# Attention and dense stages on one core: row sums guarded by tensor-tensor addition, evictions and transposes reordered

## The edit

In attention, the addition of 1e-9 becomes a tensor-tensor addition with a tile set once to 1e-9, and VectorE waits for its first two memsets. ScalarE's two accumulator evictions a pair move one step earlier, behind that step's rounding and ahead of its exponential. In dense, the four transposed chunks of the next group are made in two halves at two places; the eviction of o_ps comes behind the first g_hi of the new group; and the first slice of w_out is split ahead of the first rows.

```diff
+        tiny = sb("tiny", [P, TILES])
...
             def body(p, r, first=False, second=False, last=False):
                 for i in range(TILES):
-                    if i == 2 and not first:
+                    round_hi(p, r, STEPS[i][0], first)
+                    if i == 1 and not first:
                         evac(p - 1, 1, second)
-                    if i == 7:
+                    if i == 6:
                         evac(p, 0, first)
-                    round_hi(p, r, STEPS[i][0], first)
                     if not last:
                         exp(p + 1, 1 - r, i)
...
-                nc.vector.tensor_scalar(guarded[:], row_sum[r][:], 1e-9, None, ALU.add).then_inc(norm_step, 1)
+                nc.vector.tensor_tensor(guarded[:], row_sum[r][:], tiny[:], ALU.add).then_inc(norm_step, 1)
...
+            nc.vector.memset(tiny[:], 1e-9)
             nc.vector.memset(zeros[:], 0.0).then_inc(zero_set, 1)
+            dve.wait_ge(zero_set, 1)
...
 # dense, TensorE
-            def turn_y(g, first):
-                pe.wait_ge(gated, g * GT + GT)
-                for c in range(DC):
+            def turn_y(g, first, chunks=range(DC)):
+                if 0 in chunks:
+                    pe.wait_ge(gated, g * GT + GT)
+                for c in chunks:
...
                         if f + 2 == KF:
-                            turn_y(g + 1, False)
+                            turn_y(g + 1, False, (2, 3))
                         up(g + 1, f + 2 - KF, False)
+                    if f + 3 == KF and not last:
+                        turn_y(g + 1, False, (0, 1))
                     down(g, f, first)
...
 # dense, ScalarE
+                    if f == KF - 2 and not last:
+                        split_y(g + 1, (2, 3))
+                    split_g(g, f, first)
                     if f == 0 and not first:
                         evac_o(g - 1)
-                    split_g(g, f, first)
-                    if f == KF - 2 and not last:
-                        split_y(g + 1)
+                    if f == KF - 3 and not last:
+                        split_y(g + 1, (0, 1))
...
+            split_w(0)
             split_y(0)
             read_h(0, 0, True)
-            split_w(0)
...
 # dense, VectorE
                     if f == KF - 2 and not last:
-                        split_y(g + 1)
+                        split_y(g + 1, (2, 3))
                     split_lo(g, f, first)
+                    if f == KF - 3 and not last:
+                        split_y(g + 1, (0, 1))
...
+            split_w(0)
             split_y(0)
-            split_w(0)
```

More of the change, by code:

```diff
@@ L1465, in gate_y, with split_y @@
                 nc.scalar.activation(y_gated[:, i, :], row, ACT.Copy, scale=by).then_inc(gated, 1)
-            def split_y(g):
-                for c in range(DC):
+            def split_y(g, chunks=range(DC)):
+                for c in chunks:
                     act.wait_ge(yt_ready, g * DC + c + 1)
```

## The computation

```python
scores = scale * np.matmul(q_rot, k_rot.transpose(0, 1, 3, 2))
attn = np.exp(scores - np.max(scores, axis=-1, keepdims=True))
attn = attn / (np.sum(attn, axis=-1, keepdims=True) + 1e-09)
x = np.matmul(attn, v)
...
out[mask] = gate_w[mask, None] * (np.maximum(x[mask] @ w1[e], 0.0) @ w2[e])
...
h = y @ w_in
out = (h - np.tanh(h)) @ w_out
```

## The kernel as it stood

| What | Value |
|---|---|
| Median of three runs | 1150.19 us (1147.87 to 1151.51) |
| The profiled execution's own time | 1149.18 us |
| Its span | 1147.4 us, mean granted clock 0.964 |
| TensorE matmul busy | 994.0 us (87%) |
| VectorE busy | 622.2 us (54%) |
| ScalarE busy | 579.8 us (51%) |
| GpSimd busy | 416.0 us (36%) |
| TensorE busy in 120 to 200 us (attention) | 71.26 of 80 us |
| TensorE busy in 860 to 900 us (dense) | 39.14 of 40 us |

### Its profile

How to read it: one execution, slowest core, us unless ns; L and a number is a source line. 1 busy time by engine, 2 the same in 40 slices (tenths; PEclk the granted TensorE clock), 3 DMA queues, 4 the chain that set the end, 5 groups by cost and what they waited for, 6 DMA issues and landing times. The chain is left out here.

```text
span 1147.4 us, 18602 instructions
## 1 busy us (share of the span) xinstructions
PE 994.0 (87%) x5428; PEld 863.2 (75%) x5429; DVE 622.2 (54%) x1210; ACT 579.8 (51%) x1257; POOL 416.0 (36%) x246
## 2 busy tenths in 40 slices
PE   1988988888899108999999994999999999999996
PEld 1777877778788107888888873887988989889895
DVE  4677777777776433111111112776666666666664
ACT  2666666666665523222222223665556665555553
POOL 3988778768720164706975505000000000000000
PEclk9999999999999558999999997999999999999999
DMA  8776676666532165412542106121000000000001
GB/s 233 197 212 169 182 185 164 185 181 165 146 93 90 25 240 211 156 46 91 161 162 98 56 27 186 55 65 47 1 1 27 0 27 0 0 27 0 28 1 28
DMA packets 63077, 113.82 MB, mean 99 GB/s; under 512 B 20032, under 2 KB 24640, under 8 KB 61120
## 3 DMA queue, kind: packets, MB, share of 16 engines
q1 hardware_dynamic: 52352, 92.62, 27.8%
q10 hardware_dynamic: 7808, 11.31, 3.0%
q0 software_dynamic: 2880, 9.44, 2.4%
HBM read 60.58 MB, written 24.41 MB: 74 GB/s over the span
## 5 line engine op out<-in xcount | busy, mean ns | idle before, releaser
L1413 PE MATMUL hd_ps<-y_hi,w_hi 128*128 128x384 f32 x384 | 131.7, 343 | 4.9 <-DVE g_sb L1579 4.6
L601 DVE TENSOR_REDUCE neg_max<-ps 128x1 f32<-128x576 f32 x144 | 108.2, 751 | 40.3 <-PE ps L371 37.7
L1413 PE MATMUL hd_ps<-y_lo,w_hi 128*128 128x384 f32 x384 | 130.0, 339 | 0.0
L1413 PE MATMUL hd_ps<-y_hi,w_lo 128*128 128x384 f32 x384 | 129.8, 338 | 0.0
L1481 ACT ACTIVATE mag<-hd_ps 128x384 f32<-128x384 f32 x96 | 47.2, 492 | 159.8 <-PE hd_ps L1413 156.9
L1431 PE MATMUL o_ps<-w_hi,g_hi 128*128 128x512 f32 x288 | 114.9, 399 | 6.4 <-DVE g_lo L1588 5.7
L617 DVE TENSOR_TENSOR pt_lo<-ps,pt_hi 128x512 fp32r<-128x512 f32 x144 | 98.5, 685 | 39.9 <-ACT pt_hi L534 39.2
L514 ACT ACTIVATE probs<-ps,neg_max 128x576 f32<-128x576 f32 x128 | 95.4, 745 | 46.6 <-DVE neg_max L601 46.3
L1588 DVE TENSOR_TENSOR g_lo<-g_sb,g_hi 128x384 fp32r<-128x384 f32 x96 | 53.5, 557 | 116.8 <-ACT g_hi L1496 116.8
L534 ACT ACTIVATE pt_hi<-ps 128x512 fp32r<-128x512 f32 x144 | 86.8, 603 | 54.3 <-PE ps L418 54.2
L1431 PE MATMUL o_ps<-w_hi,g_lo 128*128 128x512 f32 x288 | 114.1, 396 | 0.0
(11 more groups left out here) (210 smaller groups left out, 2507.2 us busy)
## 6 DMA issues: line engine op xcount, KB each, us to landing
w_stage<-in_w SPq DMA_DIRECT2D x32, 512.0 KB, 3.8
raw_qk<-in_qk SPq DMA_DIRECT2D x14, 1152.0 KB, 6.1
k_hh<-qk_hi SPq DMA_DIRECT2D x64, 144.0 KB, 2.8
k_ll<-qk_lo SPq DMA_DIRECT2D x64, 144.0 KB, 2.9
sorted_rows<-zeros SPq DMA_DIRECT2D x28, 256.0 KB, 6.1
x_row<-sorted_rows ACTq DMA_DIRECT2D x20, 256.0 KB, 2.6
y_rows<-y_row ACTq DMA_DIRECT2D x20, 256.0 KB, 2.1
q_st<-qk_hi SPq DMA_DIRECT2D x32, 144.0 KB, 3.0
```

The lines of the kernel that those rows point to most:

```text
L601: nc.vector.tensor_reduce(neg_max[r][:, i:i + 1], score[(r + i) % 2], AX.X, ALU.max, negate=True).then_inc(max_done, 1)
L1413: op = nc.tensor.matmul(hd_ps[f % 2][:, 0:G], w[:, c, cols], y[:, c, :], start=c == 0 and h == 0, stop=c == DC - 1 and h == 2)
```

## On the chip

Change in run time: -0.46%.

| | Before | After |
|---|---|---|
| Median | 1150.19 us | 1145.68 us (1142.16 to 1147.83, 11 runs) |
| Ratio, 95% interval | 1 | 0.9954, 0.9937 to 0.9971 |
| The profiled execution's own time, span | 1149.18, 1147.4 us | 1145.79, 1144.0 us |
| Mean granted clock | 0.964 | 0.957 |
| Start of dense | 694.04 us | 700.20 us |

The kernel is 4.5 us faster, where 40 us were forecast. In these two traces everything ahead of dense became 6.2 us longer, and dense 9.6 us shorter.

A forecast was written before the change was run, and what follows sets the result against it. TensorE was taken to bound both attention and dense. Savings of 26 us (addition), 11 us (evictions) and 10 us (dense) sum to 47 us, taken as 40 us because of new short waits, giving 1110 us, between 1098 and 1125 us.

The forecast's parts named there:

- A tensor-tensor addition should then take about 0.2 us, and the whole wait goes: Attention: GpSimd holds only the scalar form (2.10 us), so TensorE's pt_lo wait, 1.71 us a pair, goes; 26 us.
- The earlier eviction removes the wait for out_tail: Attention: moving the evictions earlier removes TensorE's wait of 0.74 us a pair; 11 us for 15 pairs.
- Dense, 10 us: Dense: reordered o_ps eviction, split transposed chunks and earlier w_out split remove TensorE waits, 10 us together.
- the named waits: Dense: 0.86 us at each of five boundaries, most of 4.5 us in transposes, about 1.6 of 3.51 us at w_out.
- The slower case: Attention: 2.10 us hold stays, 32 evictions each add 0.87 us to the exponential-to-scores chain; about 1168 us; slower had chance 0.03.
- that slack: Attention: the exponential delayed by the earlier eviction is needed by scores only two steps later, so it has slack.

## Looking back

### Why the prediction missed

The main cause of the small gain is this: the addition of 1e-9 on nine columns, a VectorE instruction that takes 0.16 us where GpSimd is idle, is held until GpSimd's running operation ends, in its tensor-tensor form as in its scalar form. Behind it stands the pt_lo for which TensorE waits, and so this hold sets the pace of attention. The change did not remove it. The change of the form alone measured 1150.1 against 1150.64 us; leaving the addition out of the changed kernel brought 1113.18 us, and only moving it to the end of the pair brought 1114.65 us, against 1145.68 us.

- **"A tensor-tensor addition should then take about 0.2 us, and the whole wait goes"**, 26 us: this step failed. That GpSimd holds the addition was read rightly, and what the hold costs too: leaving out the addition in the kernel before took off 24.7 us. (The wait stood in twelve pairs and not in fifteen, but each of them got 1.83 us shorter and not 1.71, from 21.63 to 19.80 us.) What was wrong is that only the scalar form would be held: the tensor-tensor form is held just as long. The evidence offered was that VectorE's other tensor-tensor operations ran beside GpSimd at their usual length; but every one that runs beside GpSimd's operations reads one operand from PSUM (ps), while the new addition reads both from SBUF. It took 2.57 us and ended with GpSimd's operation. No run changed only the place of an operand.
- **"The earlier eviction removes the wait for out_tail"**, 11 us: the wait did go, but the evictions moved alone made the kernel 4.1 us slower. From TensorE's last value matmul of a pair GpSimd works for 11.0 us before the addition is let go, in the kernel before and after alike. The eviction that TensorE waited for lies inside these 11.0 us, so TensorE only came earlier to its wait for pt_lo and stood there longer, 2.1 in place of 1.7 us. In half of the pairs TensorE's granted clock then stood at 1.2 GHz for about 3 us (eight transposes took 1.91 us in place of 1.04), and such a pair took 22.62 us against 21.91 us of the others. The remaining loss, 21.91 against 21.63 us, comes together with two new waits: ScalarE stands 2.5 us in front of the eviction of the pair's first head, with its next exponential behind it, and the transposes wait 0.38 us for a PSUM buffer. No run separates them. Two waits of one loop were added up as if they were independent. Even without the hold, the early evictions are worth about 3.6 us (1 to 7) and not 11.
- **Dense, 10 us**: the named waits went, and alone the dense part measured 9.1 us (5.6 to 11.7), so the size fits. The waits of the transposes at the group boundaries and of 0.86 us behind the o_ps eviction are gone, and the wait at the start of dense fell from 3.51 to 1.89 us. But a new one of 0.82 us a boundary (1.5 us at the first) appeared where up of the next group waits for g_sb, since ScalarE and VectorE split the first two chunks (920.23 to 921.77 us in one boundary) before they compute it (g_sb ends at 924.05 us, the matmul starts at 924.10 us). All of TensorE's waits in dense fell from 28.7 to 22.0 us, by 6.7 us, while dense became 9.6 us shorter. Part of the rest is the granted clock behind the wait at the start of dense, 0.51 for 2.75 us before and 1.00 after. That part is not in every trace, as with dense alone the clock there was 0.75 and then 0.61 over 5.4 us. The other part is in no row of waits and stays open. That the sum of waits came so near is thus in part luck.
- **The slower case**, in which the hold stays and each eviction puts 0.87 us on the chain from exponential to scores, priced at 1168 us, was half of what happened: the hold stayed, but the evictions cost 4.1 us and not 28, and no row of the kernel after between 120 and 280 us has TensorE waiting for an exponential, so that slack was read rightly. The chance of 0.95 for faster by over 0.3% came true by the dense part alone, and a hold that stays without slow evictions, which is what happened, had no price and no chance in the forecast.

### What to carry to other kernels

When a short VectorE instruction ends at the same moment as a GpSimd instruction, don't infer from instructions with an input in PSUM how one with all operands in SBUF will run. Nor do SBUF operands settle it: the addition of either form was held, and a reciprocal of the same shape, from SBUF to SBUF, was not. It is cheaper to move such an instruction to where nothing stands behind it; here that alone brought 31 us (1145.68 to 1114.65). Before two waits of one engine are added up, look whether both lie on one loop: a wait saved inside a stretch that another engine's fixed chain ends, here 11.0 us of GpSimd, is worth nothing.

### What the runs showed of the hardware

- An fp32 addition of 128x9 takes 0.16 us where GpSimd is idle and up to 2.63 us beside a GpSimd operation of 2.64 us (in the kernel with the new dense stage alone). The scalar and the tensor-tensor form behave alike. When the addition was moved, it met another GpSimd operation and ended with that one, at 154.96 against 154.93 us.
- A reciprocal of the same shape, from SBUF to SBUF, took 0.21 us beside a running GpSimd operation; it isn't held. The Trainium skill's "SBUF — State Buffer", section "Who interferes with whom", says that an instruction with at most one SBUF input outside the two-port modes doesn't contend; the run agrees.
- Stretches with a granted clock of 0.50 came more often where TensorE's wait for pt_lo was 2.1 us than where it was 1.7 us. Of twelve pairs between 70 and 320 us six show one in the kernel after, and six in the kernel with the early evictions alone; one does in the kernel before, two with dense alone and four with the tensor-tensor addition alone; none does in the three in which no such wait is left. The median over all runs of the mean granted clock was 0.955 and 0.956, then 0.961 to 0.962 in the other three, and about 0.964 without the wait. That the 0.4 us of waiting are what does it is not shown by itself.
- The kernel with dense alone, whose attention is that of the kernel before, starts dense at 698.15 us, not at 694.04. A few us between two single traces, ahead of dense, need therefore be no effect of the code.
